# VectorE's order around the ELU: a group's first two sums ahead of the preceding group's last two ELU tiles

**Profile.** One profiled execution on the slowest core, in us unless ns is written; L12 is line 12 of the kernel. 1 busy time (PEld: TensorE's weight loads), 2 busy tenths in 40 slices (PEclk: granted clock), 3 DMA queues, 4 the chain that ended last, 5 costly groups with the idle time before them and its releaser, 6 DMA issues.

```text
span 1111.3 us, 17092 instructions
## 1 busy us (share of the span) xinstructions
PE 1042.6 (94%) x6074; PEld 969.4 (87%) x6074; DVE 643.1 (58%) x1107; ACT 521.3 (47%) x1175; POOL 485.1 (44%) x543
## 2 busy tenths in 40 slices
PE   8999999998899999999999999588888899999998
PEld 7898888888898999999999999588888887888886
DVE  7899989977756465564424243666666654222221
ACT  6899989974322223233224243445544454222221
POOL 2886588877646656556402113434333246000000
PEclk9999999999999999999999999899999999999999
DMA  6555545522023122133433322224332464444433
GB/s 149 132 125 127 126 109 120 130 50 68 29 74 117 50 87 73 67 124 129 133 90 95 92 80 86 76 79 131 105 105 86 171 209 128 128 128 128 120 95 98
DMA packets 161476, 117.89 MB, mean 106 GB/s; under 512 B 100784, under 2 KB 142768, under 8 KB 161392
## 3 DMA queue, kind: packets, MB, share of 16 engines
q1 hardware_dynamic: 161392, 116.80, 36.1%
HBM read 74.45 MB, written 37.75 MB: 101 GB/s over the span
## 4 chain that ended last, share of the span: by engine, by line
PE 67%; DVE 9%; POOL 8%; issue 6%; ACT 6%; SPq 3%; DMA 1%; DVEq 0%; ACTq 0%; POOLq 0%
PE ps_m L1021 25%; PE ps_m L1090 16%; PE ps_m L1060 11%; PE ps_o L957 4%; POOL B_f L694 3%; PE ps_w L916 3%; PE ps_s L904 2%; PE ps_s L898 2%; POOL mid L835 2%; ACT mid L1297 2%; DVE sum_x L1459 2%; DVE sum_u L1459 2%; ACT mid L1214 2%; DVE A_lo L1464 1%; DVE B_lo L1470 1%
## 5 line engine op out<-in xcount | busy, mean ns | idle before, releaser
L1021 PE MATMUL ps_m<-B_hi,A_hi 128*128 128x384 f32 x840 | 288.3, 343 | 50.3 <-DVE sum_x L1459 39.9
L1021 PE MATMUL ps_m<-B_lo,A_hi 128*128 128x384 f32 x840 | 284.7, 339 | 0.0
L1021 PE MATMUL ps_m<-B_hi,A_lo 128*128 128x384 f32 x840 | 284.6, 339 | 0.0
L1021 PEld LDWEIGHTS ps_m<-B_hi,A_hi 128*128 128x128 f32 x840 | 160.6, 191 | 60.6 <-DVE sum_x L1459 48.2
L1021 PEld LDWEIGHTS ps_m<-B_hi,A_lo 128*128 128x128 f32 x840 | 160.8, 191 | 0.0
L1021 PEld LDWEIGHTS ps_m<-B_lo,A_hi 128*128 128x128 f32 x840 | 160.6, 191 | 0.0
L835 POOL TENSOR_SCALAR mid<-mid 128x384 f32<-128x384 f32 x96 | 55.4, 577 | 138.1 <-ACT mid L1297 138.1
L1563 DVE TENSOR_TENSOR g_lo<-g_f,g_hi 128x768 fp32r<-128x768 f32 x48 | 49.8, 1044 | 111.7 <-ACT g_hi L1301 111.6
L1090 PE MATMUL ps_m<-w_hi,g_hi 128*128 128x512 f32 x288 | 112.3, 390 | 1.0 <-POOL w_lo L825 0.7
L1090 PE MATMUL ps_m<-w_hi,g_lo 128*128 128x512 f32 x288 | 112.1, 389 | 0.0
L1090 PE MATMUL ps_m<-w_lo,g_hi 128*128 128x512 f32 x288 | 112.1, 389 | 0.0
(11 more groups left out here) (113 smaller groups left out, 2239.9 us busy)
## 6 DMA issues: line engine op xcount, KB each, us to landing
g_mid<-mid SPq DMA_DIRECT2D x24, 768.0 KB, 3.4
g_f<-g_mid SPq DMA_DIRECT2D x48, 384.0 KB, 3.3
u_mid<-mid SPq DMA_DIRECT2D x18, 768.0 KB, 3.4
u_f<-u_mid SPq DMA_DIRECT2D x33, 384.0 KB, 3.1
k_nat<-in_k SPq DMA_DIRECT2D x64, 128.0 KB, 2.7
q_nat<-in_q SPq DMA_DIRECT2D x64, 128.0 KB, 2.7
out<-y_sb SPq DMA_DIRECT2D x18, 256.0 KB, 3.9
o_sum<-o_both SPq DMA_DIRECT2D x31, 144.0 KB, 2.3
```

What stands on the lines that cost most here:

```text
L1021: last = pe.matmul(bank(g, at), x[j][:, a, k, :], y[c][:, b, k, :], start=(opens and i == 0), stop=closes, skip_group_check=not opens)
```

**Starting point.**

| what | us |
|---|---|
| median of three runs | 1113.73 |
| the profiled execution, its own time | 1113.08 |
| its span in the trace | 1111.3 |
| TensorE matmuls, busy | 1042.6 (94%) |
| VectorE busy | 643.1 (58%) |
| ScalarE busy | 521.3 (47%) |
| GpSimd busy | 485.1 (44%) |
| TensorE busy in 420 to 520 us (first layer's groups) | 100.0 of 100 |
| TensorE busy in 600 to 780 us | 159.1 of 180 |
| TensorE busy in 780 to 850 us | 60.1 of 70 |
| mean granted TensorE clock, share of full | 0.989 |

**Computes.**

```python
attn = softmax(where(mask, q @ k.T / 8, -1e9)) @ v        # mask: blocks of 64
x = attn.transpose(0, 2, 1, 3).reshape(2304, 512)
g = x @ w_gate
x = (g * sigmoid(g) * (x @ w_val)) @ w_out                # first feed-forward layer
h = x @ w_in
return where(h > 0, h, exp(min(h, 0)) - 1) @ w_out2       # second one
```

**Change tried.** In the second layer VectorE takes U2 and X1 of a group before the last two ELU tiles (elu 2 and 3) of the preceding group, and that group's low parts (now `parts_beside`) after C22 instead of ahead of U2. In the first layer, in the early pairs of groups, a_add and b_add on GpSimd and the low parts on VectorE get other places; ScalarE's high parts of the first three B slots (raw blocks and slot 2) no longer wait for b_add, and b_to_lo waits for it itself.

```diff
--- before.py
+++ after.py
@@ -788,23 +788,26 @@
             for e in range(NE):
                 p, c = SEQ1[e]
                 if e == 0:
-                    for i in range(8):
-                        a_add(2 + i // 4, i % 4)
-                if e == 1:
                     for i in range(4):
-                        b_add(2, i)
+                        a_add(2, i)
                 if e == 2 * NC - 1:
                     for i in range(4):
                         a_add(4, i)
                 for i, (what, sig) in enumerate((("C22", 1), ("C21", 3), ("C12", 4))):
                     gp.wait_ge(sig_done, 4 * e + sig)
                     times(e, WHERE[what], what, 0)
-                if e == 2 * NC - 1:
+                if e in (0, 2 * NC - 1):
                     for i in range(4):
-                        a_add(5, i)
+                        a_add(5 if e else 3, i)
+                if e == 2:
+                    b_add(2, 2)
+                    b_add(2, 3)
                 for i, what in enumerate(("C22", "C21", "C12")):
                     gp.wait_ge(mul_done, 6 * e + i + 1)
                     times(e, WHERE[what], what, 1)
+                if e == 1:
+                    b_add(2, 0)
+                    b_add(2, 1)
                 if 2 <= p < NP1 - 1 and c < 2:
                     for i in range(4):
                         a_add(2 * p + 2 + c, i)
@@ -1198,7 +1201,12 @@
                 act.activation(a_half(A_hi, m % NA, i), a_half(A_f, m % NA, i), ACT.Copy).then_inc(a_hi_done, 1)
 
             def b_to_hi(bi, slot):
-                act.wait_ge(b_sums, 4 * bi + 4)
+                if slot > 2:
+                    act.wait_ge(b_sums, 4 * bi + 4)
+                elif bi < NC:
+                    act.wait_ge(x_done, HP * ((2 * CH * (bi + 1) - 1) // S + 1))
+                else:
+                    act.wait_ge(y1_out, 4 * (bi - NC + 1))
                 act.activation(B_hi[bi % NC][:, slot, :, :], B_f[bi % NC][:, slot, :, :], ACT.Copy)\
                     .then_inc(b_hi_done, 1)
 
@@ -1466,6 +1474,7 @@
 
             def b_to_lo(bi, slot):
                 dve.wait_ge(b_hi_done, 7 * (bi - 1) + slot + 1)
+                dve.wait_ge(b_sums, 4 * bi + 4)
                 c = bi % NC
                 dve.tensor_tensor(B_lo[c][:, slot, :, :], B_f[c][:, slot, :, :],
                                   B_hi[c][:, slot, :, :].bitcast(FP32), ALU.subtract).then_inc(b_lo_done, 1)
@@ -1500,28 +1509,31 @@
                     group_sum(g, "C22")
                     if e == 1:
                         b_to_lo(1, 4 * i)
+                        b_to_lo(1, 4 * i + 1)
+                    elif e == 2 and i == 1:
+                        b_to_lo(2, 0)
+                        b_to_lo(2, 1)
+                    elif e == 3:
+                        b_to_lo(2, (3, 5)[i])
+                        if i == 1:
+                            b_to_lo(2, 6)
+                    elif e in (0, 2 * NC - 1) and i == 1:
+                        a_to_lo(4 if e else 2, 0)
+                        a_to_lo(4 if e else 2, 1)
                     if i == 0:
                         c11_times(g, (sig_done, 4 * e + 2))
                     else:
                         c11_times(g, (c11_used, g))
                     group_sum(g, "C21")
                     if e == 1:
-                        b_to_lo(1, 4 * i + 1)
                         b_to_lo(1, 4 * i + 2)
-                    elif e == 2:
-                        b_to_lo(2, 2 * i)
-                    elif e == 3 and i == 1:
-                        b_to_lo(2, 5)
-                    elif e in (0, 2 * NC - 1) and i == 1:
-                        a_to_lo(4 if e else 2, 0)
-                        a_to_lo(4 if e else 2, 1)
                     group_sum(g, "C12")
                     if e == 1 and i == 0:
                         b_to_lo(1, 3)
-                    elif e == 2:
-                        b_to_lo(2, 2 * i + 1)
-                    elif e == 3:
-                        b_to_lo(2, 4 + 2 * i)
+                    elif e == 2 and i == 1:
+                        b_to_lo(2, 2)
+                    elif e == 3 and i == 0:
+                        b_to_lo(2, 4)
                     elif e in (0, 2 * NC - 1) and i == 1:
                         a_to_lo(5 if e else 3, 0)
                         a_to_lo(5 if e else 3, 1)
@@ -1563,16 +1575,9 @@
                 dve.tensor_tensor(g_lo[s % NS][:, :, :], g_f[s % NS][:, :, :], g_hi[s % NS][:, :, :].bitcast(FP32),
                                   ALU.subtract).then_inc(g_lo_done, 1)
 
-            for g3 in range(G3):
+            def parts_beside(g3):
+
                 p, c = SEQ3[g3]
-                g = G1 + g3
-                for what in ("U2", "X1", "C22", "C21"):
-                    group_sum(g, what)
-                elu(g3, 0)
-                group_sum(g, "C12")
-                elu(g3, 1)
-                elu(g3, 2)
-                elu(g3, 3)
                 if g3 < 3:
                     for slot in range(*((0, 2), (2, 5), (5, 7))[g3]):
                         b_to_lo(2 * NC - 1, slot)
@@ -1583,6 +1588,23 @@
                 if G3 - 4 <= g3 < G3 - 2:
                     g_to_lo(2 * (g3 - G3 + 4))
                     g_to_lo(2 * (g3 - G3 + 4) + 1)
+
+            for g3 in range(G3):
+                g = G1 + g3
+                group_sum(g, "U2")
+                group_sum(g, "X1")
+                if g3 > 0:
+                    elu(g3 - 1, 2)
+                    elu(g3 - 1, 3)
+                group_sum(g, "C22")
+                if g3 > 0:
+                    parts_beside(g3 - 1)
+                group_sum(g, "C21")
+                elu(g3, 0)
+                group_sum(g, "C12")
+                elu(g3, 1)
+            elu(G3 - 1, 2)
+            elu(G3 - 1, 3)
 
             def y2_to_sb(ch):
                 dve.wait_ge(out2_done, NP2 * (ch + 1))
```

**After the run.** The kernel now needs 3.7% less time.

The changed kernel takes 1071.15 us (median of 4 runs, 1070.79 to 1072.40) against 1112.76 us of the kernel before beside it: a ratio of 0.9625, 95% interval 0.9601 to 0.9648, 41.6 us faster. The forecast was 1085 us with a range of 1077 to 1095. The profiled execution took 1071.09 us, its span is 1069.3 us (before: 1111.3).

What follows compares the result with a forecast made beforehand. TensorE sets the time but is held up by VectorE: 34.8 us of waits less 8 that stay saves 27 us, plus 2 in the first layer, so 1113.7 - 29 = 1085 us, range 1077 to 1095.

Steps and rivals of the forecast that it cites:

- the X1 sum holds P4: Second layer's groups, 690 to 890 us: TensorE waited 34.8 us, 21 times, on the sum whose bank P4 reuses.
- a loop through C22, ScalarE, GpSimd and back: Second layer, after the change: a four-engine loop of 7.3 to 7.4 us against TensorE's 7.2, leaving 0.1 to 0.2 a group.
- The feared slower way: Second layer: C22 behind two ELU tiles makes P3 2 us late in 24 groups, 48 us, kernel 1127 us; slower 0.02.
- The size of what could be saved: Second layer's groups: 34.8 us of TensorE waits on X1, less 8 that stay, gives 27 us saved.
- The first groups' remainder: Second layer's first groups: about 5 us of waits stay, where low parts still delay C21 and the next X1.
- The first layer was put at 2 us: First feed-forward stage, 250 to 520 us: earlier low parts give back 2 of 5.3 us of waits on A_lo.

**Why the forecast had the direction right and the size wrong.**

The main cause of the outcome: in the second layer TensorE had been held up, in every group but the first, by VectorE, which took ELU tiles and low parts ahead of the sums that free the PSUM banks (of a group's seven products, P4 writes the bank that the sum X1 has read, and P3 the one that C22 has read; U2 comes just before X1). The new order took that stage from 225.3 to 191.2 us, 34.1 of the 42.0 us between the two profiles. With that part of the change alone the kernel took 1081.1 us instead of 1114.5.

- **That the X1 sum holds P4, and that moving U2 and X1 ahead frees it: right.** The waits on sums in that SBUF tile fell from 36.5 us to 3.2, and what is left is for C22, not X1. Each half of the edit alone does about half: with U2 and X1 ahead but low parts ahead of C22 the stage took 210.8 us, with low parts behind but ELU tiles ahead of U2 206.7, and with both 191.7.
- **That a loop through C22, ScalarE, GpSimd and back remains: right; that it takes 7.3 to 7.4 us and costs 0.1 to 0.2 us in each steady group, 3 in all: a little too long.** A low-part tile put in that loop, ahead of C22, where it takes 1.00 us, made a steady group 8.15 us long, so without it the loop takes about 7.15 us (estimated from the two), and TensorE's own 7.28 us are the longer. After the change the 19 groups behind the first four took 140.0 us, 1.7 more than 19 times 7.28, and almost all of that in four groups, three apart (7.39, 7.75, 7.76 and 7.77 us). Most of the others took 7.28. The feared slower way, C22 late for P3 behind ELU tiles that wait for GpSimd, came by 2.5 us in the second group and by 0.3 to 0.6 us in four others, not by 2 us in all 24.
- **The size of what could be saved, 34.8 us, less 8 that would stay, was the step that failed.** It was the sum of the wait rows on one releaser in a window that ended at 890 us. The stage ended at 909 us and took 225.3 us where 24 groups at the pace of their matmuls take 174.7: 50.6 us were to be had. The wait rows of the whole stage come to 37.3 us. They count from the modelled end of a matmul, 0.33 us after its start, while the next one normally starts after 0.17 us, so each wait costs 0.16 us more than its row: from start to start the waits were 42.2 us. Another 8.0 us were slow matmuls, 5.7 of them at half clock. By rows of that kind 37.3 us fell to 10.4, a gain of 26.9, which is what the forecast gave this stage (27). That agreement is luck: 2.5 us more than 34.8 stood in the rows, and 2.4 more than 8 stayed. The true gain of waits was 29.8.
- **The half clock was left out.** Before the change, waits of 7.6, 4.5, 3.2 and 2.3 us in this stage each brought a stretch at 1.2 GHz. It cost 5.7 us, and 2.9 us after. Single slow matmuls right behind waits cost 2.3 us before and 0.8 after, which was left out too. That waits bring the half clock was shown by putting some in where there were none: five of 3.6 to 11.3 us cost 9.9 us beyond themselves, and of five shorter ones those of 2.4 and 3.3 us were followed by half clock, those of 0.1, 1.4 and 2.2 us were not. This term also differs between executions: with the same code in the first layer it was 0, 1.3, 1.3 and 2.6 us in four profiles.
- **The first groups' remainder, put at 5 us, was 10.5 us**, of which 2.9 are half clock. It was put down to low parts in front of C21 and the next X1. The longest wait of these groups, 2.5 us in the second, was for C22 behind an ELU tile that GpSimd's block sums of B (1.8 us each) had made late; low parts (2.69 and 2.40 us) stand in the chain ahead of the 2.0 us wait in the fourth. The 4.1 us wait for the first low part of w_out at the end was not foreseen either: before, TensorE had waited 0.7 us there; as the groups ended earlier, the same load was late. Signalling it in smaller parts made that wait 0.9 us instead of 4.2, from start to start (1068.4 us in all).
- **The first layer was put at 2 us and gave 7: the other term that was mis-sized.** 5.5 us came in its groups and 1.5 in the product behind; with the first layer's edits alone the kernel took 1105.5 us instead of 1114.5. VectorE's low parts moved alone gave most of the first (the stage at 267.6 us instead of 272.7, the kernel at 1108.3 instead of 1115.3), of which 3.6 us are the wait for A_lo (5.3 to 1.7). The forecast took the earlier low parts for worth less than half of that wait, with no row for it. ScalarE's earlier high parts gave 1.2 us in the product behind, not measurable in the whole.

The bridge from 29 us forecast to 42.0 in the traces: 2.9 us of waits that the rows do not show, 4.3 of slow matmuls (2.8 of them clock), 5.0 in the first layer and the product behind it, and 1.1 up to the first layer's second group, mostly attention, which the change does not touch and which took 257.5 to 260.4 us from profile to profile; 0.2 went at the end.

What stays open: which part of the first groups' remaining 10.5 us is due to GpSimd's block sums of B. Putting the weights' sums later, beside the smaller parts of that load, took the stage from 189.5 to 188.0 us and could not be told apart in the whole time.

**What to carry to other kernels.**

Where an in-order engine frees the buffers of the bottleneck, put the instructions that free them at the earliest place where their inputs are there. What nobody waits for soon goes behind the last of them. To size such a gain, don't add up wait rows: compare the stage's length with the number of its matmuls times their usual distance; the difference also holds what the clock costs. Then look at what had been hidden behind the waits (here a weight load), since it comes next.

**What the runs showed of the hardware.**

A wait of TensorE can cost more than itself. In the twelve profiles, from 258 us on, each of the 22 waits over 3.1 us ended in a stretch at a granted clock of 0.5, which is 1.2 GHz, or was followed by one, and so were 26 of the 45 waits of 2.3 to 3.1 us and 6 of the 22 of 1.9 to 2.3 us (all from start to start). The five put in where there was no other wait cost about 2 us each on top. A wait of 0.6 to 1.6 us in each steady group before the change brought none in 154 us at full clock (735 to 889 us). In three profiles one of 1.2 us was followed by half clock, where waits of 2.3 and 1.1 us had stood in the 9 us ahead of it. The Trainium skill, page "TensorE: Matmul & The Clock Gate", section "HAM oscillation — how this bites in real kernels", describes the same: a wait for data lets the clock fall, and the next tile starts slow. The traces agree in kind; the waits in its example are of 3 to 5 us, and here one of 2.4 us was enough in one place, while 2.9 us were not in another.

VectorE's tiles with both inputs in SBUF took longer beside an instruction of GpSimd. VectorE and GpSimd after the change, in the first group of the second layer and in a later one:

```profile
684.10 2.19 DVE L1571 SCALAR_TENSOR_TENSOR mid<-sum_x,mid 128x384 f32<-128x384 f32 x1 [1.39 <-POOL mid L838]
...
686.70 0.56 DVE L1571 SCALAR_TENSOR_TENSOR mid<-ps_m,mid 128x384 f32<-128x384 f32 x1
...
692.57 0.55 DVE L1467 TENSOR_TENSOR sum_x<-ps_m,sum_x 128x384 f32<-128x384 f32 x1
...
741.90 1.09 DVE L1571 SCALAR_TENSOR_TENSOR mid<-sum_u,mid 128x384 f32<-128x384 f32 x1
```

```profile
684.03 1.85 POOL L694 TENSOR_TENSOR B_f<-B_f 128x768 f32<-128x768 f32 x1
...
691.52 4.53 POOL L682 TENSOR_TENSOR A_f<-A_f 128x256 f32<-128x256 f32 x4
...
740.83 3.58 POOL L682 TENSOR_TENSOR A_f<-A_f 128x256 f32<-128x256 f32 x4
```

The ELU tile of two SBUF inputs took 2.19 us beside a block sum of 1.85 us and 1.09 us beside the weights' sums, against 0.55 us alone; the tile and the sum that read PSUM took 0.56 and 0.55 us, the latter in the midst of GpSimd's 4.53 us. The Trainium skill, page "SBUF — State Buffer", section "SBUF: two separate sides", says that VectorE with two SBUF inputs and a GpSimd instruction that reads SBUF take a shared pair of ports in turn, each for a whole instruction. The trace agrees. It may be one reason why groups with the weights' sums took up to 7.77 us instead of 7.28; that these sums also hold GpSimd's own part of the ELU is another, and no run here separated the two.
